# Attention tiles half as wide, blocks transposed on all partitions at once, and two groups prepared ahead of the folding of weights

### What does this kernel compute?

```python
k_n = k / (norm(k) + 1e-6)
for t in range(S):                     # S = 768, state is D x D = 48 x 48 per head
    y[t] = q[t] @ state
    v_old = k_n[t] @ state
    state = state + beta[t] * outer(k_n[t], v[t] - v_old)
x = y as (3072 tokens, 384)
P = exp(x @ w_gate - max), then 8 times normalised over rows and columns
out = sum over e of P[:, e] * (relu(x @ w1[e]) @ w2[e])     # 384 -> 1024 -> 384
a = out @ v1;  b = out @ v2
result = ((a * b) @ w3) @ w_out        # 384 -> 1024 -> 1024 -> 384
```

### What does the change do?

The tiles k_turned, gram, q_turned, gates and t_turned go from 128 to 64 columns: both heads of a pair use the same columns on their own partitions, and the zero halves go. ScalarE copies a bank out in one instruction on 128 partitions instead of two on 64, and a bank holds 8 slots of products instead of 4. The Gram matrix is made in two strips of 32 rows, the second with its columns swapped, so that all diagonal blocks lie in columns 0 to 31; one transpose takes them, and two give the inverses. A masked ScalarE copy spreads them into t_turned. The separate k_diag tiles and their loads go: k_rows keeps three groups. Queries of group 0 and keys of group 1 stand ahead of the folding.

```diff
 @block.sync body
                     sp.wait_ge(made, at_k(g + 1) + TURN)
                     load_pad(k_tokens, g + 2, k_pad, kp_loaded)
-                    sp.wait_ge(norm_step, NORM * g + 2 * NORM)
-                    load_k(g + 2)
+                    if g > 0:
+                        sp.wait_ge(upd_done, TURNS * g)
+                        load_k(g + 2)
...
-                    load_diag(g + 2, par)
 sync, ahead of the loop
             load_pad(k_tokens, 0, k_pad, kp_loaded)
-            load(k_in, 0, k_raw, k_loaded)
+            load_k(0)
+            load_pad(q_tokens, 0, q_pad, qp_loaded)
             load_v3(0)
+            sp.wait_ge(made, at_k(0) + TURN)
+            load_pad(k_tokens, 1, k_pad, kp_loaded)
+            load_k(1)
             sp.dma_start(v_out_sb, ...)
+            load(v_in, 0, v_raw, v_loaded)
             load_v3(1)
...
 gpsimd body
-                for i, a in enumerate((1, 3)):
-                    pool.tensor_copy(t_turned[rows, :, rows], d2_turned[rows]).then_inc(t_copied, 1)
...
 scalar
             def copy_wide(at, n, dst, p):
-                bank = prep_bank[n % 4][:, 0:4 * HALF].rearrange("q (p t) -> q p t", p=4)
-                for head in HEADS:
-                    act.copy(dst[head, p:p + 4, head], bank[head]).then_inc(copied if head.start else first_rows, 1)
+                act.copy(dst[:, p:p + 8].rearrange("q p t -> q (p t)"), prep_bank[n % 4][:]).then_inc(copied, 1)
...
             def body
+                act.wait_ge(inv_ready, 2 * g + 1)
+                for x in range(2):
+                    act.activation(t_turned[:, :, x * BLK:(x + 1) * BLK], d_turned[:], ACT.Copy, scale=in_block[:, x:x + 1]
+                                   ).then_inc(t_copied, 1)
 scalar, ahead of the loop
             keys(0, 0)
             lengths(0)
+            queries(0)
+            keys(1, 1)
+            lengths(1)
             turned(0)
             for i in range(FC):
                 v3o_row(i)
-                if i == MEASURE1:
-                    lengths(1)
-            queries(0)
-            keys(1, 1)
             loop(body)
 vector
-                dve.transpose(l_prob[rows], gram[par][rows, :, rows].rearrange("q p t -> q t p")).then_inc(prob_ready, 1)
-                dve.transpose(b_prob[rows], b_hat[rows]).then_inc(prob_ready, 1)
+                dve.transpose(l_prob[:], gram[par][:, :, 0:BLK].rearrange("q p t -> q t p")).then_inc(prob_ready, 1)
+                dve.wait_ge(norm_step, NORM * g + NORM)
+                dve.transpose(b_prob[:], b_hat[:]).then_inc(prob_ready, 1)
...
+            def give_blocks():
+                dve.transpose(d_turned[:].rearrange("q p t -> q t p"), d_prob[:]).then_inc(inv_ready, 1)
+                dve.transpose(d_blocks[:].rearrange("q p s -> q s p"), d_prob[:].rearrange("q i j -> q j i")).then_inc(inv_ready, 1)
...
 tensor
+            def grams(at, j, par):
+                out = bank(at, TURN + j)
+                for i in range(8):
+                    for head in HEADS:
+                        feats = slice(head.start, head.start + D)
+                        both = k_turned[par][feats, 8 * j + i].rearrange("q (x t) -> q x t", x=2)
+                        for x in range(2):
+                            rows = slice(head.start + x * BLK, head.start + (x + 1) * BLK)
+                            mm = pe.matmul(out[rows, i * CHUNK:(i + 1) * CHUNK], both[:, x], both[:, ::-1] if x else both,
+                                           start=True, stop=True)
+                mm.then_inc(made, 1)
...
             def keys(g, par):
                 for j in range(TURN):
                     turn_pairs(at_k(g), j, k_pad)
+                pe.wait_ge(copied, at_k(g) + TURN)
                 for j in range(WIDE):
-                    products(at_k(g), j, par, k_turned[par])
+                    grams(at_k(g), j, par)
...
 tensor, ahead of the loop
             keys(0, 0)
+            queries(0, 0)
+            keys(1, 1)
             turn(0)
             pe.wait_ge(vo_loaded, 16)
             for i in range(FC):
                 v3o_row(i)
             pe.wait_ge(v3o_ready, FC)
-            queries(0, 0)
-            keys(1, 1)
             loop(body)
```

More of the change, by code:

```diff
@@ L25 @@
 NBLK = 128 // BLK
+AHEAD = 3
 HEADS = (slice(0, HALF), slice(HALF, 2 * HALF))
@@ L83, in attention @@
         ident = sb("ident", [128, 128])
-        earlier = sb("earlier", [128, 128])
+        later = sb("later", [128, 128])
+        earlier = sb("earlier", [128, CHUNK])
         k_pad = sb("k_pad", [128, B * H, HALF])
         q_pad = sb("q_pad", [128, B * H, HALF])
-        k_raw = sb("k_raw", [128, SLOTS, D])
+        k_rows = [sb(f"k_rows{i}", [128, SLOTS, D]) for i in range(AHEAD)]
+        b_raw = [sb(f"b_raw{i}", [128, SLOTS]) for i in range(AHEAD)]
         v_raw = sb("v_raw", [128, SLOTS, D])
-        b_raw = sb("b_raw", [128, SLOTS])
         square = sb("square", [128, PAIRS, D])
@@ L93, in attention @@
         b_hat = sb("b_hat", [128, SLOTS])
[L95 to L102, removed]
+        k_turned = [sb(f"k_turned{i}", [128, SLOTS, CHUNK]) for i in range(2)]
+        gram = [sb(f"gram{i}", [128, SLOTS, CHUNK]) for i in range(2)]
+        q_turned = sb("q_turned", [128, SLOTS, CHUNK])
+        gates = sb("gates", [128, SLOTS, CHUNK])
+        t_turned = sb("t_turned", [128, SLOTS, CHUNK])
+        in_block = sb("in_block", [128, 2])
         l_prob = sb("l_prob", [128, BLK, BLK])
@@ L106, in attention @@
         b_prob = sb("b_prob", [128, BLK])
-        d2_turned = sb("d2_turned", [128, SLOTS, BLK])
+        d_blocks = sb("d_blocks", [128, SLOTS, BLK])
+        d_turned = sb("d_turned", [128, SLOTS, BLK])
         gd = sb("gd", [128, SLOTS, BLK])
-        delta = sb("delta", [128, QUADS, QP + 1, D])
-        state = sb("state", [128, QUADS, QP + 1, D])
+        delta = sb("delta", [128, QUADS, QP, D])
+        state = sb("state", [128, QUADS, QP, D])
         y = sb("y", [128, PAIRS, D])
@@ L115, in attention @@
         w1_raw, w2_raw = (early[:, i * FC * DM:(i + 1) * FC * DM].rearrange("q (f n) -> q f n", f=FC) for i in range(2))
-        v_out_sb = gram[1].rearrange("q p t -> q (p t)")[:, 0:FC * DM].rearrange("q (m n) -> q m n", m=FC)
-        v3_space = gates[:].rearrange("q p t -> q (p t)").rearrange("q (i s m) -> q i s m", i=2, s=2)
+        v_out_sb = early[:, 0:FC * DM].rearrange("q (m n) -> q m n", m=FC)
+        v3o_sb = early[:, FC * DM:(FC + 2) * DM].rearrange("q (s n) -> q s n", s=2)
+        v3_space = early[:, 2 * FC * DM:2 * FC * DM + 4 * F].rearrange("q (i s m) -> q i s m", i=2, s=2)
         v3_sb, v3_turned = v3_space[:, 0], v3_space[:, 1]
[L120 to L128, removed]
+        consts_zero, consts, earlier_ready = sem("consts_zero"), sem("consts"), sem("earlier_ready")
+        pads_zero, tiles_zero = sem("pads_zero"), sem("tiles_zero")
+        blocks_ready = sem("blocks_ready")
+        kp_loaded, qp_loaded, v_loaded = sem("kp_loaded"), sem("qp_loaded"), sem("v_loaded")
+        k_loaded = [sem(f"k_loaded{i}") for i in range(AHEAD)]
         norm_step, length_done = sem("norm_step"), sem("length_done")
         v_ready = sem("v_ready")
-        made = sem("made")
-        copied = sem("copied")
-        first_rows = sem("first_rows")
+        made, copied, first_rows = sem("made"), sem("copied"), sem("first_rows")
         prob_ready, inv_step, inv_ready = sem("prob_ready"), sem("inv_step"), sem("inv_ready")
@@ L157, in attention @@
         STATE = HALF + D
-        FIRSTS = 128 - BLK
-        TURN, WIDE = PAIRS // 4, SLOTS // 4
-        BODY = 4 + 2 * (TURN + WIDE)
+        TURN, WIDE, COMPOSE = PAIRS // 4, SLOTS // 8, 4
+        BODY = COMPOSE + 2 * (TURN + WIDE)
         def at_k(g):
-            return 0 if isinstance(g, int) and g == 0 else BODY * g - 4
+            return 0 if g == 0 else BODY * g - COMPOSE
         def at_q(g):
@@ L170, in at_t, with k_there @@
         def at_t(g):
-            return BODY * g + (2 if isinstance(g, int) and g == GROUPS - 1 else 3) * (TURN + WIDE)
+            return BODY * g + (2 if g == GROUPS - 1 else 3) * (TURN + WIDE)
+        def k_there(g):
+            return k_loaded[g % AHEAD], 128 * (g // AHEAD) + 128
         def loop(body):
             for g in range(GROUPS):
-                body(g, g // 2, g % 2, g < GROUPS - 1, g < GROUPS - 2)
+                body(g, g % 2, g < GROUPS - 1, g < GROUPS - 2)
         @block.sync
@@ L189, in load_pad, with body @@
                     sp.dma_start(dst[c * CHUNK:(c + 1) * CHUNK, :, 0:D], src[g, c]).then_inc(loaded, 16)
[L191 to L195, removed]
             def load_k(g):
-                load(k_in, g, k_raw, k_loaded)
-                load(beta_in, g, b_raw, k_loaded)
-            def body(g, gh, par, nxt, nxt2):
+                load(k_in, g, k_rows[g % AHEAD], k_loaded[g % AHEAD])
+                load(beta_in, g, b_raw[g % AHEAD], k_loaded[g % AHEAD])
+            def body(g, par, nxt, nxt2):
                 if nxt2:
```

(146 more changed lines are left out.)

46 lines of the change are left out of this document (13 added, 33 removed).

### What does the profiler show before the change?

The page is one execution under the profiler, slowest core; times in us unless marked ns, Lnnn a source line. Parts: engine busy times, 40 slices in busy tenths (PEclk is TensorE's granted clock), DMA queues, the critical chain, the costliest instruction groups (busy, mean ns, idle before and its releaser), DMA issues.

```text
span 2384.8 us, 40329 instructions
## 1 busy us (share of the span) xinstructions
PE 2225.7 (93%) x15798; PEld 1868.0 (78%) x15798; DVE 773.2 (32%) x1352; ACT 576.4 (24%) x1133; POOL 515.4 (22%) x407
## 2 busy tenths in 40 slices
PE   6777777889999999999999999999999999999996
PEld 4576667777888888888888888888888888788885
DVE  5777887452122222222222222222222221311111
ACT  3554444411121121121112112112111211322221
POOL 3222112211031131032113013113112210522321
PEclk9988887999999999999999999999999999999998
DMA  9665543301020020001001002001000100100000
GB/s 174 97 82 82 77 61 82 95 4 47 4 62 9 9 62 7 6 27 43 9 8 58 9 9 62 9 9 44 22 9 14 56 9 4 53 14 13 13 19 21
DMA packets 235525, 89.02 MB, mean 37 GB/s; under 512 B 180144, under 2 KB 228272, under 8 KB 235440
## 3 DMA queue, kind: packets, MB, share of 16 engines
q1 hardware_dynamic: 235440, 87.79, 16.9%
HBM read 76.66 MB, written 11.11 MB: 37 GB/s over the span
## 4 chain that ended last, share of the span: by engine, by line
PE 78%; DVE 1%; issue 0%; POOL 0%; ACT 0%; DMA 0%; DVEq 0%; POOLq 0%; ACTq 0%
PE mbank L1095 33%; PE mbank L1109 33%; PE mbank L1266 8%; PE mbank L1281 4%; DVE sums L1033 0%; DVE x_lo L1228 0%; POOL early L953 0%; DMA stage<-v3o 0%; DVE early L1017 0%; DVE h_lo L1008 0%; DVE x_hi L1231 0%; ACT x_lo L1191 0%; ACT h_hi L982 0%; DVE stage L1244 0%; DVEq L732 0%
## 5 line engine op out<-in xcount | busy, mean ns | idle before, releaser
L1008 DVE SCALAR_TENSOR_TENSOR h_lo<-mbank,h_hi 128x512 fp32r<-128x512 f32 x384 | 265.5, 692 | 963.5 <-ACT h_hi L982 963.4
L982 ACT ACTIVATE h_hi<-mbank 128x512 fp32r<-128x512 f32 x384 | 229.6, 598 | 1265.6 <-PE mbank L1095 1265.6
L1095 PE MATMUL mbank<-x_hi,w_hi 128*128 x1152 | 450.8, 391 | 12.3 <-DVE h_lo L1008 10.9
L1095 PE MATMUL mbank<-x_hi,w_lo 128*128 x1152 | 450.3, 391 | 0.0
L1095 PE MATMUL mbank<-x_lo,w_hi 128*128 x1152 | 450.1, 391 | 0.0
L1109 PE MATMUL mbank<-h_hi,w_hi 128*128 128x512 f32 x1152 | 448.6, 389 | 0.0
L1109 PE MATMUL mbank<-h_hi,w_lo 128*128 128x512 f32 x1152 | 448.3, 389 | 0.0
L1109 PE MATMUL mbank<-h_lo,w_hi 128*128 128x512 f32 x1152 | 448.1, 389 | 0.0
L953 POOL TENSOR_TENSOR early<-early 128x512 f32 (+1 forms) x144 | 182.5, 1296 | 1119.8 <-DVE early L1017 1093.5
L1095 PEld LDWEIGHTS mbank<-x_hi,w_hi 128*128 128x128 f32 x1152 | 217.4, 189 | 58.9 <-issue 13.7
L1095 PEld LDWEIGHTS mbank<-x_lo,w_hi 128*128 128x128 f32 x1152 | 217.5, 189 | 45.2
(11 more groups left out here) (158 smaller groups left out, 2045.8 us busy)
## 6 DMA issues: line engine op xcount, KB each, us to landing
stage<-in_moe_w_dram SPq DMA_DIRECT2D x128, 192.0 KB, 2.6
early<-p_rows SPq DMA_DIRECT2D x48, 256.0 KB, 3.2
k_pad<-in_k_dram SPq DMA_DIRECT2D x12, 384.0 KB, 6.5
k_raw<-in_k_dram SPq DMA_DIRECT2D x24, 192.0 KB, 5.1
q_pad<-in_q_dram SPq DMA_DIRECT2D x12, 384.0 KB, 7.3
v_raw<-in_v_dram SPq DMA_DIRECT2D x24, 192.0 KB, 4.3
x_rows<-y SPq DMA_DIRECT2D x96, 48.0 KB, 2.5
early<-x_rows SPq DMA_DIRECT2D x6, 768.0 KB, 5.7
```

Of the source, the lines that this page charges most:

```text
L982: act.activation(h_hi[:, f % RING], banks[f % 2][:], ACT.Relu).then_inc(high_h, 1)
L1008: dve.scalar_tensor_tensor(h_lo[:, f % RING], banks[f % 2][:], 0.0, h_hi[:, f % RING].bitcast(F32), ALU.max, ALU.subtract).then_inc(low_h, 1)
L1095: mm = pe.matmul(banks[f % 2][:], w[:, f, rows], x[:, k, tile], start=first, stop=(k == K - 1 and x is xl))
```

### How fast was the old version?

| what | value |
|---|---|
| median of 3 runs | 2387.59 us (2387.33 to 2387.7) |
| profiled execution | 2386.59 us, span 2384.8 us |
| PE busy over the span | 2225.7 us (93%) |
| 0 to 50 us: PE, DVE, ACT, POOL busy; DMA share | 50.00, 24.14, 20.07, 19.75 us; 0.96 |
| 320 to 350 us: PE, DVE, ACT, POOL busy; DMA share | 25.84, 28.87, 12.72, 2.77 us; 0.57 |
| 350 to 380 us: PE, DVE, ACT, POOL busy; DMA share | 19.64, 18.86, 17.85, 12.19 us; 0.13 |
| granted TensorE clock in those three | 0.93, 0.89, 0.78 |
| last product of the attention's inverse (L481) starts | 397.5 us |
| first matmul of the experts in the chain that ended last | 474.97 us |

### What was predicted before the run?

Only the first 440 us change, a ring of VectorE, TensorE and ScalarE: three bodies give 8 us each, one 11, the last part 3, plus 10 ahead of the loop; 48 us, so 2340 us, range 2320 to 2360.

### Faster or slower?

Run time stayed within half a per cent, down by 0.41%.

The kernel after takes 2379.53 us (median of 8 runs, 2371.77 to 2383.9) against 2387.99 us before in the same comparison: a ratio of 0.9959, interval 0.9949 to 0.9969. It is faster by 0.4%, where 2% was forecast. The profiled execution took 2379.68 us, its span 2377.9 us.

The account below looks back on a forecast made before the run.

Parts of the forecast that it names:

- from that subtraction to the next queries 25 us stay: In each attention body, the stretch from VectorE's first subtraction to TensorE's next queries was taken to remain 25 us.
- The strongest case for a slower kernel: Folding held until 75 us by full DMA queues, every taking stalled 10 us more on late keys: 2393 us; slower 0.02.
- Late keys: In three bodies the norms, at the inverse's first step, meet keys and betas issued too late, leaving 1 us of gain.
- the 4 us that the faster taking could give: Taking once instead of four times saves about 6 us before the inverse; TensorE's compose and residuals let at most 4 remain.
- Queries and keys: TensorE's pass paced by ScalarE's copies, 21 us a body, was to take 13 to 15 us, 5 to 7 less.
- the sum of 8 us for three bodies and 11 for the fourth: Predicted savings per attention body from shorter queries and keys plus faster taking: 8 us in three bodies, 11 in one.
- 3 in the last group: Giving, with two transposes instead of six, is hidden except before the last group, where 3 us come back.
- The 10 us ahead of the loop: Folding starts and ends later, but queries and keys behind it go and the first inverse runs ahead: 10 us saved.
- ScalarE's second lengths: Ahead of the loop, these wait for the keys of group 1, so the folding starts near 47 us instead of 29.35.

### Why was the prediction wrong?

The prediction was 2340 us, with a range of 2320 to 2360; the kernel took 2379.53 us. Faster was right, its size was not: 8 us instead of 48.

**Main cause.** The change also narrows the matmuls with the attention's state from 64 to 48 partitions per head (the lines of the diff that are printed don't show this one), and TensorE then ran the chunks of the attention mostly at 1.2 GHz, where before it ran at 2.4 for about half of that time. A body is cut here at three marks: the start of TensorE's queries, the taking (VectorE's first transpose) and VectorE's first subtraction. The granted clock over the stretch from a body's first subtraction to the next queries fell from between 0.74 and 0.78 to between 0.55 and 0.62, the five stretches and the last chunks became 27.6 us longer, and the 32.6 us won elsewhere in the attention shrank to 5. With these matmuls back at 64 rows, the added ones being zero, and all else of the change kept, the kernel took 2353.12 us. With 48 rows put into the kernel before, and nothing else, that became 23 us slower (2413.63 against 2390.2 us), its clock 0.50 to 0.61 in the same five stretches. So the cause is shown from both sides.

**The step that failed: "from that subtraction to the next queries 25 us stay".** The prediction took this stretch over from one body of before as fixed and gave no reason for it. It measured 29.5 to 31.9 us, with the same number of matmuls (577) and the same 24.2 us of VectorE in it. The step thus counted nothing for TensorE's clock, and the last chunks, 6.3 us longer than before, weren't priced for it either. The row behind that number was itself a mixture of both clocks: in the same stretch of before, groups of four matmuls start 0.213 us apart up to 335.6 us and 0.117 us behind it, and its granted clock is 0.78. A stretch that stands between two clocks can't be carried over when the matmuls in it change shape. The time of a single matmul was no warning: at either level, 48 and 64 rows run at the same pace. The strongest case for a slower kernel named late weights and late keys and left the clock out as well.

The Trainium skill, in "TensorE: Matmul & The Clock Gate", section "What's actually happening", says that the gate goes by how busy the engine has lately been. By that rule alone this fall isn't to be foreseen: in the stretches at 0.50 TensorE is busy for 30.8 of 31.3 us in the profile. The section "HAM oscillation — how this bites in real kernels" tells of a fall behind waiting times of the engine; here the clock fell at 349.5 us in the middle of a run of matmuls (kernel before with 48 rows), so this case's trace shows another way into it.

**Late keys: foreseen, but charged too little.** Of the 4 us that the faster taking could give, the prediction left 1 us in each of three bodies because keys and betas come late, so it charged them 9 us in all. VectorE waited 7.2, 7.7 and 3.3 us for the betas there. From taking to first subtraction, two of the three bodies became 1.2 and 1.6 us longer (14.9 to 16.0 and 16.5 us) and the third 2.7 us shorter: nothing in sum, instead of 3 us. With the loads issued a body earlier, the three pieces from queries to first subtraction became 16 us shorter. Some 9 us of that reached the end at the low clock, as much as the prediction had charged, and 14.9 us where the 64 rows were in too, so that TensorE had more of its fast clock.

**Queries and keys: nearly right.** I counted 5 to 7 us less for that pass. From the start of the queries to the taking it went from 22.9 us to 17.1, 16.3, 19.6 and 16.5: 3.2 to 6.6 us less. But the sum of 8 us for three bodies and 11 for the fourth takes the upper end of that range each time. Measured were 4.6, 5.0, 5.9 and 10.3 us, and 2.1 instead of 3 in the last group: 10.1 us less than counted. The estimate that no more than 4 us of the taking could be collected in the body without late keys was right too: 11.9 to 8.0 us.

**The 10 us ahead of the loop: two errors that partly cancel.** It was 4.7 us. Having queries and keys ahead of the folding is worth more than the prediction's figure: with them put back behind it, the first subtraction came 19.4 us later and the kernel took 2397.88 us. But the folding began at 52.6 us, not 47, and ended at 108 us, not 100. I put its start down to ScalarE's second lengths, yet with those moved away it still began at 52.3 us, behind a wait of 23.18 us for its weights, which are loaded late. It then waited 4.5 us for weights once more, at 82 us.

**What a corrected sum gives.** Of the 48 us counted, 27.6 were lost in the pieces behind the first subtractions, where the clock fell, 10.1 in the pieces from queries to first subtraction and 5.3 ahead of the loop; the 5 us that are left are what the end of the attention shows. With the rows at 64 the kernel takes 2353 us, within the predicted range; with the keys early as well it takes 2338.24 us. That the latter is next to the predicted 2340 is chance: the prediction had part of the key loss in it. About 2 us of the 6.9 between the two spans lie behind the attention; they weren't followed.

Not settled: why 16 rows of zeros are enough. The runs compare 48 rows with 64, in this mixture of matmuls, and nothing between or beyond. They don't isolate what the other narrowed matmuls do. The Gram matrices and products with 48 rows ran at 0.95 to 1.00. But compose, narrowed from 64 to 32 rows, ran at 1.00 in a body of before (168 to 178 us) and at 0.53 in a body after (226 to 237 us), and stayed at 0.50 to 0.60 with the 64 rows back in the products with the state. Whether its own shape or the Gram matmuls ahead of it cause that, and what it costs, wasn't tried. Nor was it tried why the last chunks lost 6.3 us in the kernel after and only 1.1 us with 48 rows in the kernel before.

### What carries over to other kernels?

Before carrying a stretch of matmuls over to a changed kernel as a fixed time, read its granted clock; where that is between the two levels, a change of the matmuls' shape can move it, and the stretch has to be priced at both. Leaving out rows of zeros saved no time per matmul here and cost about 27 us through the clock (2353.12 us with them, ratio 0.9847 against 0.9959), so a narrower contraction is to be tried by itself. When a faster stage makes its consumer start earlier, look at the issue time of the loads that the consumer needs, since they don't become faster.

### What did the runs show of the hardware?

- TensorE's clock depends on more than whether matmuls are running. In the kernel before, a stretch with 64 rows in the products with the state took 27.1 us at a granted clock of 0.74; with 48 rows it took 31.3 us at 0.50, and the profile has TensorE busy 98% of it. In the kernel after it was 29.6 us at 0.57 with 48 rows, and 25.2 us at 0.76 with 16 rows of zeros added.
- The clock fell inside a gapless run of matmuls: four matmuls every 0.117 us up to 349.5 us, every 0.213 us from there on.
- One transpose of 128 partitions by 1024 elements takes VectorE 1.95 us, as long as one of 32 partitions (1.93 us).
